# Second expert layer: full tiles for each tile's fullest expert, 128-token blocks for the rest

## The chip, the cores and the metric

The kernel runs on one core of one Trainium2 chip. The metric is the device time of one execution in microseconds (us). Engines are called by the names of the profile: PE (TensorE, with PEld for its weight loads), DVE (VectorE), ACT (ScalarE), POOL (GpSimd) and SP (SyncE, which here only issues DMAs).

## What is computed

Three layers follow each other: a delta-rule attention, a dense layer with a squared ReLU, and a mixture of experts. The change is in the last one:

```python
# N, D, E, F = 3072, 384, 8, 1024
logits = normalised(x) @ normalised(expert_emb).T / tau
expert_idx = np.argmax(logits, axis=1)
gate_w = softmax(logits)[np.arange(N), expert_idx]
for e in range(E):
    mask = expert_idx == e
    h = np.maximum(x[mask] @ w1[e], 0.0)
    out[mask] = gate_w[mask, None] * (h @ w2[e])
```

Each of the 3072 tokens goes to one expert. Evaluated on the inputs that it draws by default, the reference sends 3071 tokens to expert 7 and one to expert 5; that one lies in block 10, which is the third block of tile 2.

## The kernel before, in words

**Tiling.** The 3072 tokens are 6 tiles of 512, and each tile is 4 blocks of 128. Every product of float32 numbers is made as three products of rounded parts (`three`, L1542): a number is split into a high part (ACT, a copy that rounds to fp32r) and a low part (DVE or POOL, the difference), and high x high, high x low and low x high are added in PSUM.

**Items.** The expert layer runs as a list of items, one for each pair of a tile and an expert that has tokens in it. An item is always a full tile: all 512 tokens go through the expert's weights, and the result is added to the rows of `acc` with a gate per token (`coef`) that is zero for tokens of other experts. PE's part (`item`, L1647) has 8 steps up and 8 steps down, the down steps two behind (LAG). A step up is 9 matmuls of 512 columns into `hid[f % 4]`; a step down is, for each of the 4 blocks, 3 matmuls of 384 columns into `out[n]`. ACT makes the high part of the hidden values (L1268), DVE the low part (L1469). At the end DVE adds the four blocks to `acc` (L1507) and SP stores the 512 rows (L1097).

**The weights of the next item** are loaded and split inside the current item: SP issues eight DMAs (L1082, L1086), each after the part of the raw buffer that it overwrites has been split; ACT makes high parts (L1259, L1262), POOL the low part of w1 (L1172) and DVE that of w2 (L1463), each part after the down step that read the old weights in its place. So they also do this for an item that follows the last one and is never run. The next item's tokens are split before the current item ends, ahead of the additions on DVE's queue (L1498).

**The list.** The first five items are unrolled with a fixed tile each (`EARLY = 5`) and take the lowest expert that has tokens in it. The remaining pairs, those of tile 5 included, are ranked by a scan, turned into columns by small matmuls on PE (L1638, L1643) and matched against an iota, so that `item_e` and `item_t` list them; a run-time loop (Fori) over them is on every engine. These routing steps of DVE stand in between its steps of the items 0 to 4, those of PE at the first down step of each (`routing`, L1624).

**Order.** Each engine works its own instruction list in the written order, with semaphores between them.

Of the kernel before, what the change touches and what calls it, by code (L numbers as in the profile page):

```python
# [929 lines left out]
def moe_and_experts(nc, xT, w_in, w_out, s_in, b_in, expert_emb, tau_in, w1, w2, x2T, result):  # L930
# [9 lines left out]
    P = 128  # L940
# [4 lines left out]
    T = 512  # L945
# [3 lines left out]
    PAIRS = NT * E  # L949
# [8 lines left out]
    with ExitStack() as ctx:  # L958
# [12 lines left out]
        with nc.sbuf_tensor("m_late_weights", [P, KF - KE, 4, DM], F32R) as late_weights:  # L971
# [18 lines left out]
        logit, shifted, expd, is_best, place, chosen, coef = (  # L990
            sb(n, [P, NB, E]) for n in ("logit", "shifted", "expd", "is_best", "place", "chosen", "coef"))
        e_iota_i = sb("e_iota_i", [P, E], I32)
        e_iota, e_iota_m = sb("e_iota", [P, E]), sb("e_iota_m", [P, E])
        counts, flags, ranks, keys = (sb(n, [1, PAIRS]) for n in ("counts", "flags", "ranks", "keys"))
        early_place, early_first = sb("early_place", [1, EARLY, E]), sb("early_first", [1, EARLY])
        early_one, early_e = sb("early_one", [1, EARLY, E]), sb("early_e", [1, EARLY])
        zeros = sb("zeros", [1, PAIRS])
        n_iota_i = sb("n_iota_i", [PAIRS, PAIRS], I32)
        n_iota_c = sb("n_iota_c", [PAIRS, PAIRS])
        match = sb("match", [PAIRS, PAIRS])  # L1000
        tile_f, expert_f = (sb(n, [1, PAIRS]) for n in ("tile_f", "expert_f"))
        pair_col, key_col = sb("pair_col", [PAIRS, 2]), sb("key_col", [PAIRS, 1])
        t_iota_i, x_iota_i = sb("t_iota_i", [1, PAIRS], I32), sb("x_iota_i", [1, PAIRS], I32)
        rest_f = sb("rest_f", [1, 1])
        n_items = sb("n_items", [1, 1], I32)
        item_e, item_t = sb("item_e", [1, EARLY + PAIRS + 1], I32), sb("item_t", [1, EARLY + PAIRS + 1], I32)
# [15 lines left out]
        shifted_at, chosen_at, keys_at, match_at = (10, 31), (14, 35), 45, 47  # L1022
# [25 lines left out]
        def _(sp):  # L1048
# [39 lines left out]

            def expert_of(j):
                return sp.value_load(item_e[0:1, bass.ds(j, 1)], min_val=0, max_val=E - 1)  # L1090

            def tile_of(j):
                return sp.value_load(item_t[0:1, bass.ds(j, 1)], min_val=0, max_val=NT - 1)

            def store(j, t):
                sp.wait_ge(e["acc_ready"], SUB * (j + 2))
                sp.dma_start(result.rearrange("(b p) d -> p b d", p=P)[:, bass.ds(t * SUB, SUB), :],  # L1097
                             acc[:, bass.ds(t * SUB, SUB), :]).then_inc(e["stored"], 16)
# [7 lines left out]
            for j in range(EARLY):  # L1106
                if j + 1 < EARLY:
                    load_x(j + 1, j + 1)
                    load_w(j + 1, expert_of(j + 1))
                else:  # L1110
                    sp.wait_ge(s["x2_stored"], 16 * NT)
                    sp.wait_ge(r["items_ready"], 1)
                    load_x(EARLY, tile_of(EARLY))
                    load_w(EARLY, expert_of(EARLY))
                store(j, j)
            n = sp.value_load(n_items[0:1, 0:1], min_val=EARLY + 1, max_val=EARLY + PAIRS)
            with sp.Fori(EARLY, n) as j:
                t = tile_of(j)
                load_x(j + 1, tile_of(j + 1))
                load_w(j + 1, expert_of(j + 1))  # L1120
                store(j, t)
            sp.wait_ge(e["stored"], n * 16 + 16)
# [3 lines left out]
        def _(gp):  # L1126
# [6 lines left out]
            nc.gpsimd.iota(n_iota_i[:, :], pattern=[[1, PAIRS]], base=1, channel_multiplier=0).then_inc(s["made"], 1)  # L1133
            nc.gpsimd.iota(t_iota_i[:, :].rearrange("p (t e) -> p t e", e=E), pattern=[[1, NT], [0, E]], base=0,
# [47 lines left out]
            for j in range(EARLY):  # L1182
                for f in range(KE):
                    split_w1(j + 1, f)
# [545 lines left out]
```

## Time and profile before

| | |
|---|---|
| time, 3 runs | 1055.18 median, 1055.18 to 1058.17 us |
| the profiled execution | span 1057.6 us; its own time is the largest of the three runs as far as the span tells (1058.17 us, 0.6 above the span) |
| busy: PE, PEld | 1002.4 us (95%), 867.3 us (82%) |
| busy: DVE, ACT, POOL | 575.1 us (54%), 494.1 us (47%), 332.4 us (31%) |
| chain that ended last | PE 57% of the span, no other engine above 2% |
| attention | about 0 to 385 us |
| dense layer | about 397 to 808 us |
| items | seven, from about 808 us to the end |

The busy time of PE is the time in which at least one matmul is in flight. Matmuls overlap, so the distance between the starts of two is shorter than the duration of one; the distance ("pitch") is what a sum has to use.

### The profile page before, as it was taken

How to read it: one execution, taken by the hardware profiler on the slowest of the kernel's cores; microseconds unless marked ns; L12 is line 12 of the kernel's file. 1: busy time of each engine (PE TensorE's matmuls, PEld its weight loads, DVE VectorE, ACT ScalarE, POOL GpSimd, SP SyncE). 2: the span in 40 equal slices, each digit the busy share in tenths (PEclk: the TensorE clock that was granted, in tenths of full speed). 3: DMA queues.
4: the chain of work that ended last, by engine and by line, in shares of the span. 5: the costliest groups of instructions: out<-in, count | busy, mean ns of one | idle time of the engine just before them, and what ended most of it. 6: DMA issues, size and time to landing. Idle time of an engine off the chain costs nothing.

```text
span 1057.6 us, 26808 instructions
## 1 busy us (share of the span) xinstructions
PE 1002.4 (95%) x10997; PEld 867.3 (82%) x10997; DVE 575.1 (54%) x1067; ACT 494.1 (47%) x1007; POOL 332.4 (31%) x300
## 2 busy tenths in 40 slices
PE   3799999999999849999999999999999999999997
PEld 3699998999999737887878878878786988898986
DVE  3576777777677627544343443433456355554555
ACT  2566666666666425433343333433335343343333
POOL 4655665556655400020020100200204612231223
PEclk9699999999999988999999999999999999999999
DMA  6323332333320026010010100100117055225532
GB/s 148 67 60 83 73 65 63 73 83 83 82 69 18 18 91 215 10 60 1 1 59 0 59 0 0 59 0 0 60 49 250 2 179 178 87 94 179 179 119 90
DMA packets 135818, 79.51 MB, mean 75 GB/s; under 512 B 78840, under 2 KB 126464, under 8 KB 135712
## 3 DMA queue, kind: packets, MB, share of 16 engines
q1 hardware_dynamic: 133312, 73.27, 24.4%
q10 hardware_dynamic: 2400, 4.72, 1.2%
q8 instruction: 80, 1.31, 0.5%
q14 instruction: 26, 0.21, 0.1%
HBM read 63.03 MB, written 14.94 MB: 74 GB/s over the span
## 4 chain that ended last, share of the span: by engine, by line
PE 57%; DVE 2%; ACT 2%; issue 1%; DMA 1%; DVEq 0%; ACTq 0%; SPq 0%
PE m_out L1544 29%; PE m_hid L1544 27%; ACT m_x_f L1243 1%; DVE m_act_r L1442 1%; PE m_out L1564 1%; DMA m_raw<-in_moe_w_in_dram 1%; DVE m_ex_lo L1458 1%; PE m_out L1574 0%; DVE m_g_lo L1445 0%; ACT m_g_hi L1226 0%; ACT m_act_r L1223 0%; DVE m_early_weights L1463 0%; ACT m_early_weights L1262 0%; ACTq L1245 0%; ACT m_early_weights L1259 0%
## 5 line engine op out<-in xcount | busy, mean ns | idle before, releaser
L1442 DVE SCALAR_TENSOR_TENSOR m_act_r<-m_act_r,m_sb_col 128x512 f32<-128x512 f32 x96 | 81.0, 844 | 137.5 <-ACT m_act_r L1223 137.3
L1172 POOL TENSOR_TENSOR m_early_weights<-m_raw,m_early_weights 128x384 fp32r<-128x384 f32 x64 | 71.0, 1113 | 220.7 <-ACT m_early_weights L1259 220.2
L1158 POOL TENSOR_TENSOR m_sq<-m_x_f 128x512 f32<-128x512 f32 x18 | 20.1, 1132 | 324.7 <-ACT m_x_f L1243 323.9
L1223 ACT ACTIVATE m_act_r<-m_hid 128x512 f32<-128x512 f32 x96 | 57.1, 595 | 135.3 <-PE m_hid L1544 135.3
L1226 ACT ACTIVATE m_g_hi<-m_act_r,m_sb_col 128x512 fp32r<-128x512 f32 x96 | 69.6, 725 | 101.8 <-DVE m_act_r L1442 101.8
L1544 PE MATMUL m_out<-m_early_weights,m_g_hi 128*128 128x384 f32 x448 | 115.5, 339 | 0.0
L1445 DVE SCALAR_TENSOR_TENSOR m_g_lo<-m_act_r,m_sb_col,m_g_hi 128x512 fp32r<-128x512 f32 x96 | 72.2, 752 | 76.1 <-ACT m_g_hi L1226 76.1
L1544 PE MATMUL m_hid<-m_x_hi,m_early_weights 128*128 128x512 f32 x288 | 97.8, 401 | 15.2 <-DVE m_x_lo L1331 15.2
L1544 PE MATMUL m_hid<-m_ex_hi,m_early_weights 128*128 128x512 f32 x336 | 111.2, 392 | 0.9 <-DVE m_ex_lo L1458 0.9
L583 DVE TENSOR_TENSOR a_resid_b<-a_vb,a_solve 128x384 bf16<-128x384 f32 x144 | 78.2, 552 | 54.4 <-PE a_solve L810 31.9
L1544 PE MATMUL m_out<-m_g_hi,m_early_weights 128*128 128x512 f32 x288 | 97.1, 391 | 1.1 <-DVE m_g_lo L1445 1.1
L1544 PE MATMUL m_hid<-m_x_hi,m_late_weights 128*128 128x512 f32 x288 | 96.6, 389 | 0.0
L1544 PE MATMUL m_out<-m_g_hi,m_late_weights 128*128 128x512 f32 x288 | 94.5, 389 | 0.0
L1268 ACT ACTIVATE m_g_hi<-m_hid 128x512 fp32r<-128x512 f32 x56 | 33.2, 597 | 123.9 <-PE m_hid L1544 123.9
L1544 PEld LDWEIGHTS m_out<-m_early_weights,m_g_hi 128*128 128x128 f32 x448 | 82.1, 189 | 5.0 <-issue 1.6
L1469 DVE SCALAR_TENSOR_TENSOR m_g_lo<-m_hid,m_g_hi 128x512 fp32r<-128x512 f32 x56 | 38.6, 690 | 87.1 <-ACT m_g_hi L1268 86.7
L1544 PEld LDWEIGHTS m_hid<-m_x_hi,m_early_weights 128*128 128x128 f32 x288 | 55.3, 192 | 31.2 <-issue 18.7
L1544 PE MATMUL m_out<-m_early_weights,m_g_lo 128*128 128x384 f32 x224 | 75.6, 337 | 0.0
L385 ACT ACTIVATE a_delta<-a_solve 128x384 bf16<-128x384 f32 x120 | 58.6, 491 | 33.9 <-PE a_solve L787 33.9
L1544 PEld LDWEIGHTS m_hid<-m_ex_hi,m_early_weights 128*128 128x128 f32 x336 | 63.1, 188 | 13.3 <-POOL m_early_weights L1172 1.2
L810 PE MATMUL a_solve<-a_delta,a_l_hi 128*128 128x48 bf16 x960 | 64.6, 183 | 2.4 <-ACT a_delta L385 0.8
L1544 PE MATMUL m_hid<-m_ex_lo,m_early_weights 128*128 128x512 f32 x168 | 66.1, 393 | 0.0
(212 smaller groups left out, 2392.8 us busy)
## 6 DMA issues: line engine op xcount, KB each, us to landing
m_raw<-in_moe_w_dram SPq DMA_DIRECT2D x64, 384.0 KB, 7.0
a_b_rows<-in_beta_dram SPq DMA_DIRECT2D x48, 128.0 KB, 3.2
m_x_raw<-x2T_scratch SPq DMA_DIRECT2D x8, 768.0 KB, 4.6
out_dram<-m_acc SPq DMA_DIRECT2D x7, 768.0 KB, 3.6
a_k_raw<-in_k_dram SPq DMA_DIRECT2D x24, 192.0 KB, 3.3
a_q_raw<-in_q_dram SPq DMA_DIRECT2D x48, 96.0 KB, 2.8
a_v_raw<-in_v_dram SPq DMA_DIRECT2D x24, 192.0 KB, 4.0
xT_scratch<-a_y_T SPq DMA_DIRECT2D x48, 96.0 KB, 2.1
```

The lines of the kernel that those rows point to most:

```text
L385: nc.scalar.activation(delta[:, it, gs(HG * hf + i), :], heads(d_bank(i)[:, 0:H * D], D), ACT.Copy).then_inc(sg["d_out"][i], 1)
L583: nc.vector.tensor_tensor(split(resid_b, g), split(vb, g), sum_bank(i)[:, :, :, 0:D] .rearrange("c p r d -> c r p d"), ALU.subtract).then_ ...
L810: last = nc.tensor.matmul(sum_bank(i)[:, h % HP, half(h), 0:D], part[:, g * H + h, :], delta[:, it, g * H + h, :], start=False, stop=True, ...
L1158: nc.gpsimd.tensor_tensor(sq[:, min(k, 1), :], x2_f[:, k, :], x2_f[:, k, :], ALU.mult).then_inc(s["x2_sq"], 1)
L1172: nc.gpsimd.tensor_tensor(w1_part(1, f), w1_raw[:, :, c], f32(w1_part(0, f)), ALU.subtract).then_inc(e["w1_lo_ready"], 1)
L1223: nc.scalar.activation(act_r[:, f % RING, :], hid[f % RING][:, :], ACT.Relu).then_inc(s["relu_ready"], 1)
L1226: nc.scalar.activation(g_hi[:, f % RING, :], act_r[:, f % RING, :], ACT.Identity, bias=sb_col[:, 1:2]).then_inc(s["g_hi_ready"], 1)
L1268: nc.scalar.activation(g_hi[:, f % RING, :], hid[f % RING][:, :], ACT.Relu).then_inc(e["h_hi_ready"], 1)
L1442: nc.vector.scalar_tensor_tensor(out=rr, in0=rr, scalar=sb_col[:, 0:1], in1=rr, op0=ALU.mult, op1=ALU.mult).then_inc(s["sq_ready"], 1)
L1445: nc.vector.scalar_tensor_tensor(out=g_lo[:, f % RING, :], in0=rr, scalar=sb_col[:, 1:2], in1=f32(g_hi[:, f % RING, :]), op0=ALU.add, op1= ...
L1469: nc.vector.scalar_tensor_tensor(out=g_lo[:, f % RING, :], in0=hid[f % RING][:, :], scalar=0.0, in1=f32(g_hi[:, f % RING, :]), op0=ALU.max ...
L1544: i = nc.tensor.matmul(o, a, b, start=first and n == 0, stop=last and n == len(pairs) - 1)
```

## The change

Every tile, the sixth too, gets one unrolled full item with its fullest expert (by count, the lowest of equals). What is left is listed as pairs of a 128-token block and an expert (up to 24 x 8 = 192), and a run-time loop works them as small items: all three engines' parts then go over 128 tokens only. The weights of a small item are split inside that item (high, low, up step by up step), and so are its tokens. No full item splits for a small one: the last full item splits nothing ahead. The routing steps are wider (192 places in place of 48) and more (a maximum per tile, a tile number from the block number). Gates of small items come from `coef`, with one more block of zeros for an empty list; the loop runs at least once. SP issues nothing for an item after the last. The stores: each full tile once, then after each small item the rows of the one before, at last the block alone.

```diff
-    PAIRS = NT * E
+    REST, HALF = NB * E, NB * E // 2
...
+            def load_rest_x(j, b):
+                sp.wait_ge(e["x_lo_ready"], KD * (j + 1))
+                sp.dma_start(x_raw[:, :, 0:P], x2T.rearrange("(k p) t -> p k t", p=P)[:, :, bass.ds(b * P, P)]
...
+            with sp.Fori(0, n) as k:
+                load_rest_x(NT + k, rest_of(rest_block, k + 1, NB - 1))
+                load_w(NT + k, rest_of(rest_e, k + 1, E - 1))
+                t = rest_of(rest_tile, k, NT - 1)
+                sp.wait_ge(e["acc_ready"], SUB * (NT + 1) + k)
+                store(t)
+            b = rest_of(rest_block, n, NB - 1)
+            sp.wait_ge(e["acc_ready"], SUB * (NT + 1) + n)
+            sp.dma_start(result.rearrange("(b p) d -> p b d", p=P)[:, bass.ds(b, 1), :], acc[:, bass.ds(b, 1), :]
...
# ScalarE
+            def rest_item(j):
+                split_item_tokens(j, P)
+                for f in range(KE + LAG):
+                    if f < KE:
+                        split_item_weights(j, f)
+                    if f >= LAG:
+                        hidden_high(j, f - LAG, P)
...
# VectorE, routing
+            def fullest_expert(a, b):
+                e_row = e_iota_m[0:1, :].unsqueeze(1).to_broadcast([1, b - a, E])
+                wide = lambda ap: ap[:, a:b].unsqueeze(2).to_broadcast([1, b - a, E])
+                step(nc.vector.tensor_reduce(tile_most[:, a:b], tile_counts[:, a:b, :], AX.X, ALU.max))
+                step(nc.vector.tensor_tensor(tile_best[:, a:b, :], tile_counts[:, a:b, :], wide(tile_most), ALU.is_ge))
+                step(nc.vector.tensor_tensor(tile_place[:, a:b, :], tile_best[:, a:b, :], e_row, ALU.mult))
+                step(nc.vector.tensor_reduce(tile_first[:, a:b], tile_place[:, a:b, :], AX.X, ALU.min))
+                step(nc.vector.tensor_scalar_add(tile_e[:, a:b], tile_first[:, a:b], float(E)))
+                nc.vector.tensor_copy(item_e[:, a:b], tile_e[:, a:b]).then_inc(r["first_ready"], 1)
+                step(nc.vector.tensor_tensor(tile_one[:, a:b, :], wide(tile_first), e_row, ALU.is_equal))
+                for t in range(a, b):
+                    own = flags[:, t * SUB * E:(t + 1) * SUB * E].rearrange("p (n e) -> p n e", e=E)
+                    last = nc.vector.tensor_tensor(own, own, tile_one[:, t, :].unsqueeze(1).to_broadcast([1, SUB, E]), ALU.is_gt)
+                step(last)
...
# VectorE, in the fifth item (rest_items): twelve steps on one row of 192 in place of four
# VectorE
+            def rest_item(k):
+                j = NT + k
+                split_item_tokens(j, P)
+                ex = dve.value_load(rest_e[0:1, bass.ds(k + 1, 1)], min_val=0, max_val=E - 1)
+                g = dve.value_load(rest_gate[0:1, bass.ds(k + 1, 1)], min_val=0, max_val=NB)
+                b = dve.value_load(rest_block[0:1, bass.ds(k + 1, 1)], min_val=0, max_val=NB - 1)
+                dve.wait_ge(e["acc_ready"], SUB * (NT + 1) + k)
+                nc.vector.tensor_copy(gate_now[:, 0:1], coef[:, bass.ds(g, 1), bass.ds(ex, 1)].rearrange("p n a -> p (n a)")
+                                      ).then_inc(e["gate_ready"], 1)
+                for f in range(KE + LAG):
+                    if f < KE:
+                        split_w2(j, f)
+                    if f >= LAG:
+                        hidden_low(j, f - LAG, P)
+                dve.wait_ge(e["down_mm"], KE * (j + 2) + RING)
...
# TensorE, routing
-                    nc.tensor.matmul(rt[0:PAIRS, 0:1], keys[:, :], ones[0:1, 0:1], start=True, stop=True
-                                     ).then_inc(r["key_mm"], 1)
+                    for c in range(2):
+                        i = nc.tensor.matmul(rt[0:HALF, c:c + 1], keys[:, c * HALF:(c + 1) * HALF], ones[0:1, 0:1],
+                                             start=True, stop=True)
...
                     for n in range(2):
-                        i = nc.tensor.matmul(rt[0:1, n * PAIRS:(n + 1) * PAIRS], pair_col[:, n:n + 1], match[:, :],
-                                             start=True, stop=True)
+                        for c in range(2):
+                            i = nc.tensor.matmul(rt[0:1, n * REST:(n + 1) * REST], pair_col[:, c, n:n + 1], match[:, c, :],
+                                                 start=c == 0, stop=c == 1)
...
# TensorE
+            def rest_item(k):
+                j = NT + k
+                pe.wait_ge(e["x_lo_ready"], KD * (j + 2))
+                for step in range(KE + LAG):
+                    f = step
+                    if f < KE:
+                        pe.wait_ge(e["h_lo_ready"], KE * j + f + 1)
+                        pe.wait_ge(e["w1_lo_ready"], KE * (j + 1) + f + 1)
+                        for n in range(KD):
+                            a_hi, a_lo = (chunk(f)[:, part, n * P:(n + 1) * P] for part in (0, 1))
+                            x_hi_part, x_lo_part = ex_hi[:, n, 0:P], ex_lo[:, n, 0:P]
+                            i = three(hid[f % RING][:, 0:P], ((a_hi, x_hi_part), (a_hi, x_lo_part), (a_lo, x_hi_part)),
+                                      n == 0, n == KD - 1)
+                        i.then_inc(e["up_mm"], 1)
+                    f = step - LAG
+                    if f >= 0:
+                        pe.wait_ge(e["h_lo_ready"], KE * j + f + 1 + RING)
+                        pe.wait_ge(e["w2_lo_ready"], KE * (j + 1) + f + 1)
+                        if f == 0:
+                            pe.wait_ge(e["acc_ready"], SUB * (NT + 1) + k)
+                        a_hi, a_lo = (h[:, f % RING, 0:P] for h in (g_hi, g_lo))
+                        w_hi, w_lo = w2_part(0, f), w2_part(1, f)
+                        i = three(out[0][:, 0:DM], ((a_hi, w_hi), (a_hi, w_lo), (a_lo, w_hi)), f == 0, f == KE - 1)
+                        i.then_inc(e["down_mm"], 1)
...
-            for j in range(EARLY):
-                item(j, static=True)
+            for j in range(NT):
+                item(j)
             pe.wait_ge(r["items_ready"], 1)
-            n = pe.value_load(n_items[0:1, 0:1], min_val=EARLY + 1, max_val=EARLY + PAIRS)
-            with pe.Fori(EARLY, n) as j:
-                item(j)
+            n = pe.value_load(n_rest[0:1, 0:1], min_val=1, max_val=REST)
+            with pe.Fori(0, n) as k:
+                rest_item(k)
```

## Rows read from the trace of the kernel before

**Rows 1.** The page, part 2: busy tenths and granted clock in 40 slices.
```profile
PE   3799999999999849999999999999999999999997
PEclk9699999999999988999999999999999999999999
```
**Rows 2.** The page, part 6: DMA issues, KB each, median us to landing.
```profile
m_raw<-in_moe_w_dram SPq DMA_DIRECT2D x64, 384.0 KB, 7.0
m_x_raw<-x2T_scratch SPq DMA_DIRECT2D x8, 768.0 KB, 4.6
out_dram<-m_acc SPq DMA_DIRECT2D x7, 768.0 KB, 3.6
...
xT_scratch<-a_y_T SPq DMA_DIRECT2D x48, 96.0 KB, 2.1
```
**Rows 3.** Chain of waits in order of time, 975 to 1058 us: start, us, what.
```profile
999.51 2.08 PE m_hid L1544 x9
1001.59 2.10 PE m_out L1544 x12
...
1013.97 2.94 DVE m_ex_lo L1458 x2
...
1017.14 6.40 PE m_hid L1544 x27
```
**Rows 4.** Timeline of ACT, end of the sixth item: start, us, what, [idle before <-releaser].
```profile
1010.00 0.60 ACT L1268 ACTIVATE m_g_hi<-m_hid 128x512 fp32r<-128x512 f32 x1 [2.76 <-PE m_hid L1544]
1011.33 1.66 ACT L1252 ACTIVATE m_ex_hi<-m_x_raw 128x512 fp32r<-128x512 f32 x3
...
1016.27 0.52 ACT L1259 ACTIVATE m_early_weights<-m_raw 128x384 fp32r<-128x384 f32 x1 [1.14 <-PE m_out L1544]
```
**Rows 5.** Timelines of DVE and POOL, single rows from 796 to 1054 us.
```profile
796.44 1.89 DVE L1458 TENSOR_TENSOR m_ex_lo<-m_x_raw,m_ex_hi 128x512 fp32r<-128x512 f32 x3
...
862.02 0.56 DVE L1463 TENSOR_TENSOR m_early_weights<-m_raw,m_early_weights 128x384 fp32r<-128x384 f32 x1
...
1006.90 1.02 POOL L1172 TENSOR_TENSOR m_early_weights<-m_raw,m_early_weights 128x384 fp32r<-128x384 f32 x1 [3.17 <-ACT m_early_weights L1259]
...
1007.27 1.06 DVE L1463 TENSOR_TENSOR m_early_weights<-m_raw,m_early_weights 128x384 fp32r<-128x384 f32 x1
...
1013.24 0.17 DVE L1496 COPY m_gate_now<-m_coef 128x4 f32 x1 [0.71 <-issue]
...
1051.30 2.18 DVE L1507 SCALAR_TENSOR_TENSOR m_acc<-m_out,m_gate_now,m_acc 128x384 f32 x4
```
**Rows 6.** Timeline of PE: short float32 matmuls, and the matmuls after a stall.
```profile
81.80 1.14 PE L770 MATMUL a_solve<-a_state,a_kbqT 128*128 128x128 f32 x8
...
816.51 1.79 PE L1564 MATMUL m_out<-m_x_f,m_router_w 128*32 128x512 f32 x6 [2.55 <-DVE m_g_lo L1469]
...
852.55 0.95 PE L1574 MATMUL m_out<-m_select,m_routes 96*128 96x8 f32 x8
```
**Rows 7.** Groups of PEld by shape: xcount | busy us, mean ns.
```profile
L1544 PEld LDWEIGHTS m_hid<-m_ex_hi,m_early_weights 128*128 128x128 f32 x336 | 63.1, 188 | 13.3 <-POOL m_early_weights L1172 1.2
```
**Rows 8.** Line 770 of the attention: xcount, duration ns min/median/max.
```profile
L770 PEld LDWEIGHTS a_solve<-a_state,a_kbqT x192: 187/192/333, 44.4 to 366.4; 128*128 128x128 f32 x192
L770 PE MATMUL a_solve<-a_state,a_kbqT x192: 275/275/561, 44.4 to 366.6; 128*128 128x128 f32 x192
```
**Rows 9.** Stretches of 1 us after the stall of rows 6: busy by engine, granted PEclk, DMA share, GB/s.
```profile
816.00:817.00 1.00, 0.49 (x3) 0.15 (x6) 1.00 (x2) 0.00 (x0) 1.00 (x2) 0.85 0.74 246
...
819.00:820.00 1.00, 1.00 (x4) 1.00 (x4) 0.64 (x2) 0.00 (x0) 0.92 (x2) 0.50 0.28 99
820.00:821.00 1.00, 1.00 (x7) 1.00 (x7) 0.00 (x0) 0.00 (x0) 0.92 (x2) 0.94 0.08 16
```
**Rows 10.** Timelines of DVE and PE: routing steps inside items.
```profile
888.56 0.25 DVE L1401 TENSOR_TENSOR_SCAN m_ranks<-m_flags,m_zeros 1x48 f32<-1x48 f32 x1
...
955.17 0.33 PE L1643 MATMUL m_out<-m_match,m_pair_col 48*1 48x48 f32 x4
```

More of the change, by code:

```diff
@@ L1288, in _ @@
                 split_item_weights(0, f)
-            for j in range(EARLY):
-                item(j, with_route=j == 1)
+            for j in range(NT):
+                item(j)
             act.wait_ge(r["items_ready"], 1)
-            n = act.value_load(n_items[0:1, 0:1], min_val=EARLY + 1, max_val=EARLY + PAIRS)
-            with act.Fori(EARLY, n) as j:
-                item(j)
+            n = act.value_load(n_rest[0:1, 0:1], min_val=1, max_val=REST)
+            with act.Fori(0, n) as k:
+                rest_item(NT + k)
         @block.vector
@@ L1419, in other_items @@
                 dve.sem_inc(s["rt_out"], 1)
+                step(nc.vector.tensor_copy(rest_gate[:, 1:], rest_rows[:, 0, :]))
+                step(nc.vector.tensor_scalar_min(rest_rows[:, 1, :], rest_rows[:, 0, :], float(NB - 1)))
+                step(nc.vector.tensor_copy(rest_block[:, 1:], rest_rows[:, 1, :]))
+                step(nc.vector.tensor_scalar(rest_rows[:, 2, :], rest_rows[:, 1, :], float(SUB), None, ALU.is_ge))
+                for t in range(2, NT):
+                    step(nc.vector.scalar_tensor_tensor(out=rest_rows[:, 2, :], in0=rest_rows[:, 1, :], scalar=float(t * SUB),
+                                                        in1=rest_rows[:, 2, :], op0=ALU.is_ge, op1=ALU.add))
@@ L1526, in _ @@
             dve.sem_inc(e["stored"], 16)
-            for j in range(EARLY):
+            for j in range(NT):
                 if j == 0:
                     dve.wait_ge(r["first_ready"], 1)
-                item(j, j, zeroed=j == 0)
-            n = dve.value_load(n_items[0:1, 0:1], min_val=EARLY + 1, max_val=EARLY + PAIRS)
-            with dve.Fori(EARLY, n) as j:
+                if j == EARLY:
+                    dve.wait_ge(r["first_ready"], 2)
                 item(j)
+            n = dve.value_load(n_rest[0:1, 0:1], min_val=1, max_val=REST)
+            with dve.Fori(0, n) as k:
+                rest_item(k)
         @block.tensor
@@ L1637, in routing @@
                     pe.wait_ge(r["ch"], keys_at)
[L1638 to L1639 removed]
+                    for c in range(2):
+                        i = nc.tensor.matmul(rt[0:HALF, c:c + 1], keys[:, c * HALF:(c + 1) * HALF], ones[0:1, 0:1],
+                                             start=True, stop=True)
+                    i.then_inc(r["key_mm"], 1)
                 if j == 4:
```

242 lines of the change are left out of this document (123 added, 119 removed).

## The prediction, made before the changed kernel was run

> **What bounds the kernel now.** I read the page first: in the slices PE is busy at 9 tenths or more from the third slice on, with two dips and the last slice, and the granted clock is full except around those dips [rows 1]. PE alone makes the chain that ended last. So a change pays only as far as it takes work from PE or gives PE a wait. Then the table of DMA issues: `acc` was stored 7 times and tokens were loaded 8 times [rows 2], so the list had seven items, and one set of tokens and weights was fetched for an eighth that never ran. There are six tiles: exactly one tile had two experts. Next the chain in order of time: inside an item PE alternates 9 matmuls up in 2.08 us and 12 down in 2.10 us with nothing between [rows 3]. That is a pitch of 0.231 us at 512 columns and 0.175 us at 384 columns, and 8 x 4.18 = 33.4 us an item. The timeline of ACT gives the end of the sixth item: a weight split that waited for PE's last product starts at 1016.27 [rows 4]; I call that moment T0 = 1016.2. What follows T0 in the kernel before is 1057.6 - 1016.2 = 41.4 us: a stall of about 1 us, in which DVE still makes the next tokens' low parts (from 1013.97), until PE resumes at 1017.14 [rows 3], 33.4 us of PE, additions until 1051.30 + 2.18 = 1053.5 [rows 5], and 4.1 us until the store has landed and the core ends.
>
> **The change, part by part.**
>
> Up to T0 the six full items keep their work. The sixth, now unrolled, no longer waits for the list. What is added before T0 are routing steps. On PE: the products of line 1643 were 2, recorded as 4, of 48 columns, in 0.33 us [rows 10]; they become 4, so 8 records, of 192 columns. A float32 record of 128 columns has a pitch of 0.124 us (worked out below), so 192 take about 0.17 and 8 of them 1.3 us: +1.0 us. The doubled products of one column, here and at the router's weights, add 0.3. PE has no slack, so this counts whole: **+1.3 us** (bounds 0.5 and 2.0). On DVE: about 6 more steps in the last dense tile, 6 more in the third item and 8 more in the fifth, each between 0.15 and 0.4 us, the scan on 192 places perhaps four times its 0.25 [rows 10]: 1.5 to 4 us at a time, queued ahead of the next low part. The down step that needs this part comes two steps later, and a step is 4.2 us, so PE covers them; without that cover the dearest would cost 1 to 3 us. Weights for item 0 are loaded some 0.7 us later, which ACT's slack in those steps takes up. I count nothing.
>
> After T0 comes one small item. Its terms, in the order of the path:
>
> (a) Start. PE may not begin before DVE has split the tokens, and that now stands behind the four additions. About 0.1 us, four additions 2.18 us [rows 5], three low parts of 128 columns. Three of 512 columns take 1.89 us, 0.63 each, and one of 384 takes 0.56 [rows 5], so one of 128 takes about 0.2. With semaphores: **3.0 us** in which PE idles (bounds 2.7 and 3.8). ACT and POOL are ahead: their splits of the first three weight chunks need only down steps already done, and lie beside the 2 x 2.1 us of the last two down steps.
>
> (b) PE's work. Eight down steps now have 3 matmuls of 384 columns: 8 x 3 x 0.175 = 4.2 us. Eight up steps have 9 matmuls of 128 columns, 72 in all. No row shows an fp32r matmul of 128 columns. From below: 512 against 384 columns differ by 0.056 us per 128, so columns alone would give 0.06. From above: a plain float32 matmul of 128 columns makes two records: 192 for 96 products (24 calls of `state_read` with 4 each), [rows 8]. Eight records take 1.14 us [rows 6] and one is in flight for 0.275 [rows 8], so (1.14 - 0.275) / 7 = 0.124 each and 0.25 for a product. Between: eight float32 records with 8 columns take 0.95 us, a pitch of 0.10 to 0.11 [rows 6]. With hardly a column to stream, this must be the weight load. The fp32r load is as long (188 ns, [rows 7], against 192, [rows 8]) but comes once per product (336 = 7 x 48). So I take the load as the limit and, between 0.105 and 0.124, **0.112**: 72 x 0.112 = 8.1 us. Together **12.2 us**, 1.53 a step.
>
> Do the others keep up? Per step ACT has two weight copies (0.52 each, [rows 4], overlapping somewhat) and a 128-column ReLU (0.60 at 512 columns; some 0.3): 1.1 to 1.3 us. POOL has 1.02 [rows 5]. DVE 0.56 to 1.06 for w2, the longer beside POOL [rows 5], and 0.3 for the low part: at most 1.4. All are below 1.53, though not by much, and PE's lag of two steps (3 us) covers the chain from ACT through POOL (about 2 us). Three register loads ahead of the gate cost DVE about 1 us (two show 0.71, [rows 5]), beside PE's first two up steps. Loads of weights are issued at the start of the sixth item, 33 us ahead, and land in 7.0 us each [rows 2].
>
> (c) Clock. A stall of 2.55 us before 816.51 [rows 6] was followed by half clock (1.2 GHz), from late in the stretch 816 to 817 until early in 820 to 821 [rows 9]. Some 3.2 us at half rate lose **1.6 us**. The stall of (a) is longer, so I count the same; bounds 0, and a clock that stays low through the item, another 9 us or so.
>
> (d) End. One addition in place of four, 0.75 us. The last store is 192 KB: 96 KB land in 2.1 and 768 KB in 3.6 us [rows 2], so about 2.5, and 3.0 in place of 4.1 us to the end. The tile's own store, issued after (a), is long landed.
>
> Sum after T0: 3.0 + 12.2 + 1.6 + 0.75 + 3.0 = 20.55, against 41.4: 20.85 saved. Less 1.3 of routing: 19.5 us. The profiled execution would go from 1057.6 to 1038.1. Its span is near the largest of the three runs; taken from their median the time is 1055.2 - 19.5 = 1035.7, rounded to **1036**.
>
> On whether a weight load hides: by the 0.056 us per 128 columns above, 384 columns alone take 0.169, and the pitch is 0.175 [rows 3]; a load of 0.105 on top would make 0.27. The Trainium skill (TensorE: Matmul & The Clock Gate, "The mechanism") says that a weight load overlaps with matmuls in flight only where it goes to another group of rows; here each one takes all 128 rows. By this rule the load would be added to each short product, the second rival below. The trace is against it for 384 columns.
>
> **The rivals.**
>
> Short fp32r products cost what plain float32 ones cost. For it: nothing here streams fp32r below 384 columns, and the mode could be given up for short ones. Against it: the count of records and the equal load. 72 x (0.25 - 0.112) = 9.9 us more; a single record as long as that of 512 columns (0.231) gives 8.6. Time 1045.
>
> Loads that don't hide behind short matmuls. The pitch becomes 0.105 + 0.056 = 0.16, 72 x 0.05 = 3.5 us more. For it: 128 columns may be too short to cover a load. Against it: eight float32 records of 128 columns kept 0.124. Time 1039.
>
> The clock stays at 1.2 GHz through the small item, since PE streams less densely there. 12.2 us of work take twice as long: 12.2 - 1.6 = 10.6 us more, 1046. Against it: in the attention PE's matmuls are shorter still, and the clock is full [rows 1].
>
> **Slower than before**: the number of small items. Seven pairs of tile and expert say that one tile has a second expert, but not in how many of its blocks. Each further block costs start, work and addition, 3.0 + 12.2 + 0.75 = 16 us. Two blocks would leave 3.5 us of gain, and from the third on the change loses (12.5 us, 1068; four blocks 1084). Against it stands the reference: on its drawn inputs a single token goes to the other expert. The same side is reached where half clock meets plain float32 cost: 8 x (9 x 0.5 + 3 x 0.35) = 44 us of work, 1066 or so.
>
> That the change doesn't do what it says would show as seven full items; the counts of the reference leave no room for it.
>
> **How the numbers follow.** The forecast has a chance of 0.64 (its own range 1032 to 1040: pitch 0.105 to 0.124, clock loss 0 to 1.6, starts up to 3.8), float32 cost 0.20, unhidden loads 0.05, low clock 0.06, more blocks or both mishaps together 0.05. The range 1031 to 1047 takes in the first four and leaves out one small case and their tails. About 0.3% (3 us) is what a measurement can tell. All cases but the last are faster: 0.94; within 3 us 0.02 (two blocks); slower 0.04.
>
> **What would show it.** Six stores of 768 KB and one of 192 KB; 72 products of 128 columns in `m_hid`, whose pitch decides between 0.06, 0.11, 0.16 and 0.25; a stall of PE near 3 us after the sixth item, released by the low token part; half clock for about 3 us behind it; PE, and not POOL or DVE, busy in each step of the small item; about 20.5 us from the end of the sixth item to the end. The forecast is wrong if the steps are paced by the splits, if routing delays an item, or if the small item takes over 20 us of PE's time.

## The result and the profile after

The changed kernel takes 1048.57 us (median of 4 runs, 1046.12 to 1048.98), the kernel before beside it 1056.63: a ratio of 0.9911, 95% interval 0.9896 to 0.9925. It is faster by about 8 us, where 19.5 were forecast, and the time lies above the range. A second set of runs gave 1048.56 against 1057.98.

The list is what was forecast. Transfers of the changed kernel (KB each, median us to landing): six full stores and a single small one, and one load of 128 tokens.

```profile
out_dram<-m_acc SPq DMA_DIRECT2D x6, 768.0 KB, 4.5
...
m_x_raw<-x2T_scratch SPq DMA_DIRECT2D x1, 192.0 KB, 3.0
out_dram<-m_acc SPq DMA_DIRECT2D x1, 192.0 KB, 1.9
```

The slices of its page, to be held against [rows 1]: the granted clock now ends in a 5, and a slice is 26 us, so for most of the last one TensorE ran at 1.2 GHz.

```profile
PE   4799999999999857999999999999999999999998
...
PEclk9899999999999988999999999999999999999995
```

PE's timeline at the small item (start, duration, what, and in brackets the wait before it):

```profile
1015.35 0.34 PE L1611 MATMUL m_out<-m_early_weights,m_g_lo 128*128 128x384 f32 x1
1018.78 0.32 PE L1611 MATMUL m_hid<-m_ex_hi,m_early_weights 128*128 128x128 f32 x1 [3.09 <-DVE m_ex_lo L1498]
...
1019.05 0.39 PE L1611 MATMUL m_hid<-m_ex_hi,m_early_weights 128*128 128x128 f32 x2
...
1019.38 0.39 PE L1611 MATMUL m_hid<-m_ex_hi,m_early_weights 128*128 128x128 f32 x2
...
1021.25 0.63 PE L1611 MATMUL m_hid<-m_ex_hi,m_early_weights 128*128 128x128 f32 x2
...
1021.89 0.63 PE L1611 MATMUL m_hid<-m_ex_hi,m_early_weights 128*128 128x128 f32 x2
```

The wait is the forecast stall: 3.09 us, released by the low token part. From 1019.05 to 1019.38 three products of 128 columns start, a pitch of 0.11 us, as forecast. From 1021.25 to 1021.89 again three, but now 0.213 each. The stretches of 2 us (PE busy, granted clock, DMA share, GB/s) say why:

```profile
1016.00:1018.00 2.00, 0.00 (x0) 1.00 0.00 0
1018.00:1020.00 2.00, 1.22 (x11) 1.00 0.44 163
1020.00:1022.00 2.00, 2.00 (x15) 0.71 0.64 230
1022.00:1024.00 2.00, 2.00 (x10) 0.50 0.00 0
...
1038.00:1040.00 2.00, 2.00 (x8) 0.50 0.00 0
```

The clock fell some 2 us after PE resumed and stayed at 0.50 (1.2 GHz) to the end of the item, though PE was busy without a break. The chain of waits shows what a step cost (start, us, what):

```profile
1024.02 1.81 PE m_hid L1611 x9
1025.83 1.07 PE m_out L1611 x3
...
1037.35 3.00 PE m_out L1611 x9
...
1040.66 0.62 DVE m_acc L1574
```

A step is 1.81 + 1.07 = 2.88 us where 1.53 was forecast. PE, not the splits, sets it: ACT and POOL sit idle in each step until PE, or what follows it, releases them. ACT's and POOL's timelines:

```profile
1025.87 0.28 ACT L1280 ACTIVATE m_g_hi<-m_hid 128x128 fp32r<-128x128 f32 x1 [1.78 <-PE m_hid L1611]
```
```profile
1026.64 1.00 POOL L1185 TENSOR_TENSOR m_early_weights<-m_raw,m_early_weights 128x384 fp32r<-128x384 f32 x1 [1.88 <-ACT m_early_weights L1272]
```

### The profile page after: what moved, and what is told of

It is laid out like the page before. It is cut to its first block, busy times and chain, and to the rows that moved or that the text cites. A ratio compares the mean times of both kernels' runs of the same rounds, so it can differ in the third digit from the quotient of the medians.

```text
span 1043.7 us, 26542 instructions
## 1 busy us (share of the span) xinstructions
PE 989.5 (95%) x10935; PEld 856.9 (82%) x10935; DVE 564.2 (54%) x1077; ACT 482.0 (46%) x988; POOL 323.9 (31%) x292
## 4 chain that ended last, share of the span: by engine, by line
PE 56%; ACT 2%; DVE 2%; DMA 1%; issue 1%; SPq 0%; ACTq 0%; DVEq 0%
PE m_out L1611 29%; PE m_hid L1611 25%; DMA m_raw<-in_moe_w_in_dram 1%; DVE m_act_r L1482 1%; ACT m_x_f L1256 1%; PE m_out L1633 1%; PE m_out L1643 0%; DVE m_g_lo L1485 0%; ACT m_g_hi L1239 0%; DVE m_early_weights L1350 0%; ACT m_act_r L1236 0%; ACT m_early_weights L1213 0%; ACTq L1258 0%; ACT m_early_weights L1275 0%; SPq L1061 0%
## 5 line engine op out<-in xcount | busy, mean ns | idle before, releaser
L1185 POOL TENSOR_TENSOR m_early_weights<-m_raw,m_early_weights 128x384 fp32r<-128x384 f32 x56 | 61.1, 1095 | 210.6 <-ACT m_early_weights L1272 210.0
L1611 PE MATMUL m_hid<-m_ex_hi,m_early_weights 128*128 128x512 f32 (+1 forms) x336 | 109.4, 389 | 3.1 <-DVE m_ex_lo L1498 3.1
L1611 PE MATMUL m_out<-m_early_weights,m_g_hi 128*128 128x384 f32 x400 | 106.9, 349 | 0.0
L1280 ACT ACTIVATE m_g_hi<-m_hid 128x512 fp32r<-128x512 f32 (+1 forms) x56 | 30.7, 553 | 135.2 <-PE m_hid L1611 135.2
L1508 DVE SCALAR_TENSOR_TENSOR m_g_lo<-m_hid,m_g_hi 128x512 fp32r<-128x512 f32 (+1 forms) x56 | 35.4, 633 | 87.4 <-ACT m_g_hi L1280 87.2
L1611 PEld LDWEIGHTS m_out<-m_early_weights,m_g_hi 128*128 128x128 f32 x400 | 75.3, 196 | 4.0 <-issue 1.2
L1611 PEld LDWEIGHTS m_hid<-m_ex_hi,m_early_weights 128*128 128x128 f32 x336 | 66.5, 204 | 13.8 <-issue 3.4
L1611 PE MATMUL m_out<-m_early_weights,m_g_lo 128*128 128x384 f32 x200 | 69.5, 347 | 0.0
L1611 PEld LDWEIGHTS m_out<-m_g_hi,m_early_weights 128*128 128x128 f32 x288 | 54.1, 188 | 15.4 <-issue 2.7
```

What stands on the lines that cost most here:

```text
L1185: nc.gpsimd.tensor_tensor(w1_part(1, f), w1_raw[:, :, c], f32(w1_part(0, f)), ALU.subtract).then_inc(e["w1_lo_ready"], 1)
L1280: nc.scalar.activation(g_hi[:, f % RING, 0:width], hid[f % RING][:, 0:width], ACT.Relu).then_inc(e["h_hi_ready"], 1)
L1508: nc.vector.scalar_tensor_tensor(out=g_lo[:, f % RING, 0:width], in0=hid[f % RING][:, 0:width], scalar=0.0, in1=f32(g_hi[:, f % RING, 0:wi ...
L1611: i = nc.tensor.matmul(o, a, b, start=first and n == 0, stop=last and n == len(pairs) - 1)
```

## The experiments

Two theories stood at first. **Thin** ("sparse", later A, in the expectations): products of 128 columns, each with its own weight load, are enough to bring the clock down and keep it there. **Wait** ("stall", later B): the 3 us in which PE idles bring it down, whatever comes next. In the edits below, `P` is 128.

**The same kernel again**, to have it beside the others.

> The changed kernel as it is, beside the kernels of this call. Both theories: 1046 to 1049 us, PE starts the small item some 3.1 us after the sixth item, the granted clock falls to half about 2 us later and stays there to the end; small item's products up at a pitch of 0.112 us until it falls and 0.213 after. About 2.9 us between two groups of times come from the first recovery of the clock at about 400 us, long before the change.

1048.56 us, ratio 0.9919 (0.9901 to 0.9936). In its profile the clock fell earlier, some 0.5 us after PE resumed at 1019.01 (0.87 in 1018 to 1020, then 0.50 in every stretch to 1042), and the span ended 29.4 us after the sixth item instead of 28.0. That is 1.4 of the 1.7 us by which the two profiles of this kernel differ (spans of 1045.4 and 1043.7); the expectation put the difference between runs at 400 us.

**Wider products.** Only the columns of the small item's up products change; 128 of the 256 are surplus and unused.

```diff
-                            x_hi_part, x_lo_part = ex_hi[:, n, 0:P], ex_lo[:, n, 0:P]
-                            i = three(hid[f % RING][:, 0:P], ((a_hi, x_hi_part), (a_hi, x_lo_part), (a_lo, x_hi_part)),
+                            x_hi_part, x_lo_part = ex_hi[:, n, 0:256], ex_lo[:, n, 0:256]
+                            i = three(hid[f % RING][:, 0:256], ((a_hi, x_hi_part), (a_hi, x_lo_part), (a_lo, x_hi_part)),
```

> The changed kernel, but the up products of the small item stream 256 columns in place of 128 (the added ones belong to no token of the item and aren't used). The stall before it stays. Theory 'sparse' (the clock falls because short products stream few columns for their weight loads): the clock is back at full some 3 to 4 us after PE resumes, products keep a pitch near 0.12 us, work 12.5 + 1.7 us in place of 21.5, so 7 us faster: about 1041.5. Theory 'stall' (the idle of PE ahead of the item lowers it, and once low it stays low until the end of the kernel): no change or slower, since at half clock 256 columns cost no less than 0.213 us: 1048 to 1050.

1038.27 us, ratio 0.9824 (0.9806 to 0.9843): twice the columns, and 10 us less. Stretches of PE as above:

```profile
1016.00:1018.00 2.00, 1.35 (x9) 0.85 0.51 188
1018.00:1020.00 2.00, 2.00 (x11) 0.50 0.57 205
1020.00:1022.00 2.00, 2.00 (x15) 0.80 0.00 0
1022.00:1024.00 2.00, 2.00 (x17) 1.00 0.00 0
```

The wait is there (3.09 us, ahead of 1016.65) and so is the fall, but the clock is back some 4 us later. At full clock the products keep a pitch of 0.12 us, hardly more than those of 128 columns:

```profile
1022.00 0.28 PE L1611 MATMUL m_hid<-m_ex_hi,m_early_weights 128*128 128x256 f32 x1
1022.12 0.28 PE L1611 MATMUL m_hid<-m_ex_lo,m_early_weights 128*128 128x256 f32 x1
1022.24 0.41 PE L1611 MATMUL m_hid<-m_ex_hi,m_early_weights 128*128 128x256 f32 x2
```

**Splits ahead.** The small item's tokens and weights are loaded and split inside the item before it, as for the full items; there is then a surplus item behind it that is loaded and split and not run. Its core:

```diff
             def rest_item(j):
-                split_item_tokens(j, P)
-                for f in range(KE + LAG):
-                    if f < KE:
-                        split_item_weights(j, f)
-                    if f >= LAG:
-                        hidden_high(j, f - LAG, P)
+                for f in range(KE):
+                    hidden_high(j, f, P)
+                    if f >= 3:
+                        split_item_weights(j + 1, f - 3)
+                split_item_tokens(j + 1, P)
+                for f in range(KE - 3, KE):
+                    split_item_weights(j + 1, f)
```

> The changed kernel, but weights and tokens of a small item are split inside the item before it, as the kernel before did for every item, so PE goes from the sixth item to the small one without a stall; 128 columns as in the change. Theory 'stall': the clock stays full to the end; 3.1 us of stall and 9.3 us of slow work go, about 1036.5. Theory 'sparse': the clock falls inside the small item, 2 to 5 us after its start; 3.1 us of stall go and the work takes 17 to 20 us in place of 21.5: 1042 to 1045.

> Both edits: no stall, and 256 columns. Both theories: full clock to the end, 12.5 us of work directly after the sixth item, about 1036 to 1037. If the clock falls here too, neither theory holds.

With 128 columns 1044.41 us (ratio 0.9885, 0.9865 to 0.9905), with 256 columns 1039.56 (0.9822, 0.9798 to 0.9846). The first looked like a proof of the thin theory, since the clock fell without the stall of 3 us. But its trace still had a wait of PE, 1.00 us two steps into the item, because DVE had four additions and three splits ahead of the first low part:

```profile
1017.67 1.00 PE L1614 MATMUL m_out<-m_early_weights,m_g_hi 128*128 128x384 f32 x2 [1.00 <-DVE m_g_lo L1512]
```
```profile
1016.00:1018.00 2.00, 1.00 (x8) 0.85 0.89 275
1018.00:1020.00 2.00, 2.00 (x10) 0.50 1.03 334
```

With 256 columns there was one of 0.74 us, 4 us into the item, and the clock stayed 1.00:

```profile
1021.57 0.61 PE L1614 MATMUL m_out<-m_early_weights,m_g_hi 128*128 128x384 f32 x2 [0.74 <-DVE m_g_lo L1512]
```

So the two theories were not yet told apart. In both runs the addition also came late, because register loads and the surplus item's tokens stood ahead of it: 2.8 and 3.8 us behind PE's last product, against 0.3 in the changed kernel.

**Splits ahead and no early wait.** From the kernel with splits ahead, DVE's order around the small item is changed: three splits go behind its first low parts, register loads into its fifth step, the surplus item's tokens behind the addition, and the count of small items is read ahead of the sixth item.

```diff
                 for f in range(KE):
                     hidden_low(j, f, P)
-                    if f >= 3:
+                    if f < 3:
+                        split_w2(j, KE - 3 + f)
+                    else:
                         split_w2(j + 1, f - 3)
+                    if f == 4:
+                        g, ex, b = fetch(k)
...
-                split_item_tokens(j + 1, P)
                 dve.wait_ge(e["down_mm"], KE * (j + 2) + RING)
```

> The changed kernel with three edits: the small item's weights and tokens are split inside the item before it, its up products stream 256 columns instead of 128 (128 of them are surplus and are not used), and VectorE's work around it is put in another order: the count of small items is read ahead of the sixth item, the last three splits of its down weights go behind its first three low parts, its register loads and the gate copy go into its fifth step, and the split of the next item's tokens goes behind the addition. Theory A (the clock follows how much the products stream per weight load, and the small item's time is then its products at full clock): the clock stays 1.00 through the item, no wait of TensorE over 0.3 us in it, the addition follows the last product by about 0.4 us instead of 3.8. Of the 20.7 us that the run with both edits took behind the end of the sixth item, 3.4 us at the end and 0.7 us at the start go: about 16.6 us, and the median near 1035 (1033 to 1038). Theory B (a wait of TensorE starts the fall): also full clock here, same time. If the register loads cost TensorE a wait in the fifth step, 1036.5.

> The same order of the work, with 128 columns in the small item's up products as in the changed kernel. Now TensorE meets no wait before the small item and none over 0.3 us in it. Theory A (sparse products alone bring the clock down): the clock still falls to 0.50 within about 2 to 4 us of the small item's start and stays there to its end, its products take about 20 us, about 22 us from the end of the sixth item to the end, median near 1040. Theory B (the wait of TensorE brought it down, and the thin stream only kept it down): the clock stays 1.00, the products take 13.8 us, about 16 us, median near 1034.5.

256 columns: 1037.08 us, ratio 0.9794 (0.9781 to 0.9808). 128 columns: **1036.32 us**, ratio 0.9796 (0.9781 to 0.9811). The two can't be told apart, and they are the fastest versions of all. What matters is the clock with 128 columns, PE's stretches (here busy PE, PEld, DVE, ACT, POOL, then clock, DMA share, GB/s):

```profile
1016.00:1018.00 2.00, 2.00 (x19) 2.00 (x19) 1.62 (x4) 1.22 (x3) 1.01 (x1) 1.00 0.50 164
1018.00:1020.00 2.00, 2.00 (x18) 2.00 (x18) 2.00 (x7) 0.56 (x2) 0.00 (x0) 1.00 0.92 293
...
1024.00:1026.00 2.00, 2.00 (x17) 2.00 (x16) 0.60 (x1) 1.57 (x5) 1.20 (x2) 1.00 1.08 363
```

The thin products ran at full clock from the first to the last. The thin theory falls: without a wait ahead they keep the clock, for 14 us. The first waits come late, for low parts held up by the register loads and splits, and with 3 us left no fall followed before PE was done:

```profile
1027.36 0.62 PE L1624 MATMUL m_out<-m_early_weights,m_g_hi 128*128 128x384 f32 x2 [0.41 <-DVE m_g_lo L1512]
...
1029.43 0.62 PE L1624 MATMUL m_out<-m_early_weights,m_g_hi 128*128 128x384 f32 x2 [0.62 <-DVE m_g_lo L1512]
```

**Dense products behind the wait**: the changed kernel with `0:512` in place of `0:P`; 384 columns are surplus.

> The changed kernel as it is, with the small item's up products streaming all 512 columns of the block's tile instead of 128 (384 of them are surplus and not used); its down products stay one block of 384 columns. Theory A (dense products win the clock back): the stall of 3.1 us at the start stays, the clock falls with it for 2 to 4 us and is 1.00 behind that; at full clock 96 up products of 0.23 us and 24 down products of 0.175 us take 22.1 + 4.2 = 26.3 us, with the stall and the tail about 33 us from the end of the sixth item, and a median near 1052: four times the columns for about 4 us more than the changed kernel's 28.1. Theory B (the stall alone sets the clock for the item): the clock stays 0.50 as in the changed kernel and the products take over 45 us: median near 1072.

1047.75 us, ratio 0.9897 (0.9882 to 0.9912): four times the columns in no more time than the changed kernel takes (1048.56). The wait is the same, and the clock doesn't fall at all in the profiled run:

```profile
1021.57 0.49 PE L1611 MATMUL m_hid<-m_ex_hi,m_early_weights 128*128 128x512 f32 x1 [3.09 <-DVE m_ex_lo L1498]
```
```profile
1018.00:1020.00 2.00, 0.48 (x3) 1.00 0.00 0
1020.00:1022.00 2.00, 0.43 (x2) 1.00 0.04 16
1022.00:1024.00 2.00, 2.00 (x11) 1.00 1.02 371
```

The wait theory had already lost with 256 columns, where the clock came back behind the same wait. As the clock didn't fall here, this run shows no recovery, only that the same wait need not be followed by a fall. The expectation had miscounted: a small item has 8 x 9 = 72 up products and not 96, so PE's work at full clock is 72 x 0.231 + 24 x 0.175 = 20.8 us, and 21.0 were measured (1021.57 to 1042.6). Set right, it says 5.5 us less for the first theory, about 1046.5. The second would have 2 x 20.8 = 41.6 us of products in place of the 21.5 of the changed kernel (below): some 1068. What is left is a third theory, **both** (C in the expectations): a wait starts the fall, and thin products behind it keep the clock down. Against it stands a fourth (D): the splits inside the small item made it slow, and the wait counts only by its length.

**The wait put back.** From the kernel of 1036.32 us one thing is changed: where DVE splits the small item's tokens. In the first kernel that is behind the sixth item's four additions, in the second (shown here) behind the first of them.

```diff
-                split_item_tokens(j + 1, T if j + 1 < NT else P)
+                if j + 1 < NT:
+                    split_item_tokens(j + 1)
...
                     nc.vector.scalar_tensor_tensor(out=rows, in0=out[n_sub][:, 0:DM], scalar=gate_now[:, n_sub:n_sub + 1],
                                                    in1=rows, op0=ALU.mult, op1=ALU.add).then_inc(e["acc_ready"], 1)
+                    if j + 1 == NT and n_sub == 0:
+                        split_item_tokens(NT, P)
```

> The kernel of the run before with 128 columns and no wait of TensorE (1036.3 us), with one thing put back: the low parts of the small item's tokens are split behind the sixth item's four additions again, so that TensorE waits about 2.7 us (2.2 of additions, 0.5 of low parts) ahead of the small item. Weights stay split ahead. Theory C (it takes both: a wait of TensorE starts the fall, and 128-column products behind it keep the clock down; the dense 512-column products behind the same wait kept 1.00): the clock falls within some 2 us of the small item's start to 0.50 and stays; the products take about 20 us instead of 13.8; median near 1036.3 + 2.7 + 6.5 = 1045.5. Theory D (the splits of the weights inside the item were what kept it slow in the changed kernel, and the wait matters only for its length): clock 1.00, median near 1039.

> As the other one, but the three low parts go behind the first of the four additions instead of the fourth: TensorE waits about 1.1 us ahead of the small item instead of 2.7. Theory C, if any wait will do: the clock falls too and the median is near 1036.3 + 1.1 + 6.5 = 1044. If only a longer wait starts the fall: clock 1.00, median near 1037.5. The run with the weights ahead and a wait of 1.0 us two steps into the item fell to 0.50, which speaks for the first.

Behind the fourth: 1048.10 us, ratio 0.9908 (0.9893 to 0.9923). Behind the first: 1046.20, 0.9888 (0.9873 to 0.9903). PE's wait and stretches, first kernel, then second:

```profile
1020.45 0.32 PE L1627 MATMUL m_hid<-m_ex_hi,m_early_weights 128*128 128x128 f32 x1 [3.09 <-DVE m_ex_lo L1502]
```
```profile
1020.00:1022.00 2.00, 1.55 (x10) 0.76 0.13 39
1022.00:1024.00 2.00, 2.00 (x11) 0.50 0.54 164
...
1040.00:1042.00 2.00, 2.00 (x8) 0.50 0.02 4
```
```profile
1018.71 0.32 PE L1627 MATMUL m_hid<-m_ex_hi,m_early_weights 128*128 128x128 f32 x1 [2.31 <-DVE m_ex_lo L1502]
```
```profile
1018.00:1020.00 2.00, 1.29 (x12) 1.00 0.05 14
1020.00:1022.00 2.00, 2.00 (x12) 0.51 0.50 145
...
1038.00:1040.00 2.00, 2.00 (x7) 0.50 0.01 4
```

A wait of 3.09 us cost 1048.10 - 1036.32 = 11.8 us: itself, and 8.7 for the clock. (By the medians of the spans, 1046.3 and 1033.9, it cost 12.4; the time outside the span differs between the two kernels, of which more below.) One of 2.31 us (I had put it at 1.1; three low parts took 1.48 us there) cost 9.9, so 7.6 for the clock. So one edit, with the weights split ahead in all three kernels, decides whether the clock stays up or is down for the item: behind an early wait it was down, without one it stayed up. That thin products are needed to keep it down rests on the run with 256 columns, which differs from the changed kernel by the width alone. The fourth theory falls: with the splits inside the item (1048.56) and without them (1048.10) the time is about the same once the wait is there.

**The surplus item's splits last**: from the kernel of 1036.32 us, DVE's splits of down weights for the item that isn't run go behind the addition.

```diff
                     if f < 3:
                         split_w2(j, KE - 3 + f)
-                    else:
-                        split_w2(j + 1, f - 3)
...
                 split_item_tokens(j + 1, P)
+                for f in range(KE - 3):
+                    split_w2(j + 1, f)
```

> The fastest kernel so far (128 columns, no wait of TensorE) with VectorE's splits of the down weights of the next, surplus item behind the addition instead of inside the item. There its last three low parts came at 1027.0, 1027.7 and 1029.1 because of 3 us of register loads and the next item's splits of 0.55 to 1.3 us between them, and TensorE waited 0.41 and 0.62 us and the addition came at 1030.5. Without the splits the low parts follow each other by about 0.4 us: products end about 1.0 to 1.5 us sooner, median near 1035.2; if the splits behind the addition (some 4 us of VectorE) end after the last store has landed, they give 0.5 to 1 us of that back and it stays at 1036.

1038.91 us, ratio 0.9821 (0.9807 to 0.9834), 2.6 us slower, a miss. PE's waits in the item are gone, but two other things set the end. The sixth item's store, on SP's timeline, and DVE's timeline:

```profile
1023.32 0.41 SPq L1106 DMA_DIRECT2D out_dram<-m_acc  x1
```
```profile
1030.98 0.62 DVE L1583 SCALAR_TENSOR_TENSOR m_acc<-m_out,m_gate_now,m_acc 128x384 f32 x1 [2.49 <-DMA out_dram<-m_acc]
1031.51 1.86 DVE L1502 TENSOR_TENSOR m_ex_lo<-m_x_raw,m_ex_hi 128x128 fp32r<-128x128 f32 x3
1033.30 2.42 DVE L1507 TENSOR_TENSOR m_early_weights<-m_raw,m_early_weights 128x384 fp32r<-128x384 f32 x5
```

The addition waits until the sixth item's store has landed. SP issues that store only behind the eight loads of the surplus item's weights, at 1023.3, and it takes 7.5 us beside them, against 3.6 for the same store in the changed kernel, which has no such loads. In the kernel of 1036.32 us it was issued at 1022.6, took 7.5 us too and landed just before the addition at 1030.55, so products that end sooner could gain nothing there. The splits then end at 1035.7, with the span at 1036.0. This accounts for the gain that didn't come. By the two profiles 0.9 us of the loss lies before the end of the sixth item; that isn't explained, and kernels that are alike up to there differ by as much (first addition of the sixth item at 1017.52 with 256 columns and at 1016.38 with 128, both in the order without an early wait).

All together, by what stands ahead of the small item and how wide its up products are:

| PE's wait | columns | granted clock in the small item | median, us |
|---|---|---|---|
| 3.09, at its start (changed kernel) | 128 | 0.50 from 2 us on, to the end | 1048.56 |
| 3.09, at its start, weights ahead | 128 | 0.50 to the end | 1048.10 |
| 2.31, at its start | 128 | 0.50 to the end | 1046.20 |
| 1.00, two steps in | 128 | 0.50 to the end | 1044.41 |
| 0.41 and 0.62, in the last 3 us | 128 | 1.00 | 1036.32 |
| 3.09, at its start | 256 | 0.50 for about 3 us, then 1.00 | 1038.27 |
| 0.74, some steps in | 256 | 1.00 | 1039.56 |
| 0.41 and 0.61, in the last 3 us | 256 | 1.00 | 1037.08 |
| 3.09, at its start | 512 | 1.00 | 1047.75 |

In two of these profiles (waits of 2.31 and 1.00 us) the clock was back 0.3 to 0.5 us before PE's last product ended.

The clock column comes from one profile each. Every execution, profiled or not, also has a mean granted clock over its span: 0.968 to 0.977 in the 20 executions of the kernels in the first four rows, and 0.979 to 0.985 in the 26 of the other five rows and of the kernel with the surplus splits last. The two groups don't overlap, which fits a long stretch at half clock in every execution with 128 columns and an early wait, and in no other. A fall of 3 us in the small item is too short for this mean to show.

## Why the prediction missed

Its steps, against the profile of the changed kernel:

- **Routing, +1.3 us on PE.** The first additions of the fourth and fifth item are 34.93 us apart, 1.14 more than before, and those of the third and fourth 33.96, 0.24 more: +1.4 in all. The cost sits where it was put:

```profile
953.49 1.46 PE L1715 MATMUL m_out<-m_match,m_pair_col 96*1 96x192 f32 x8
```

  These are the 8 records for which 1.3 was estimated, against 0.33 us in [rows 10]. DVE's routing steps cost nothing; the scan over 192 places took 0.55 us, twice and not four times its 0.25.
- **(a) The start, 3.0 us.** Measured 3.09, with the releaser named.
- **(b) PE's work, 12.2 us at full clock.** The pitches of 0.11 and 0.175 us hold wherever the clock is full. In the kernel with the surplus splits last, which has no wait of PE in the item, the products run from 1017.2 to 1029.5: 12.3 us. The records don't double, so plain float32 cost is out. So are unhidden loads, which would have made it 0.16. Between 128 and 256 columns the pitch goes only from 0.11 to 0.12 us, and with 128 columns PEld is busy all the time (2.00 of 2.00 us in the stretches above): this fits the load as the limit, with the columns beside it, as the prediction took it. Against the rule that a load hides only towards another group of rows (the Trainium skill, TensorE: Matmul & The Clock Gate, "The mechanism") this is a second row, beside that of 384 columns.
- **(c) The clock, 1.6 us.** This step failed. It took the length of the fall from another place: behind a stall of 2.55 us the clock came back in some 3 us [rows 6, 9]. There the products that follow are of 384 and 512 columns. Here they are of 128, and behind a wait they didn't win the clock back in 19 us. PE's work with the clock took 1018.78 to 1040.33, 21.5 us instead of 12.2 + 1.6 = 13.8: 7.7 us of the miss in this profile, 9 in the second one.
- **(d) The end, 0.75 + 3.0 us.** From PE's last product (1040.33) to the end of the span (1043.7): 3.4 us.

After the sixth item that makes 28.0 us against 20.55, and 29.4 in the second set. The whole account, for the second set: 41.4 - 29.4 = 12.0 us gained behind the sixth item, 1.4 lost to routing. One loss stood in no step: in this set the time of a run exceeds its span by 1.7 to 1.8 us for the kernel before and by 2.5 to 3.2 for the changed one, 1.1 us more (2.4 to 2.7 for the changed one in the first set). 12.0 - 1.4 - 1.1 = 9.5, and the medians differ by 9.4. What makes the time outside the span grow was not tried. The single profile of after starts its items 1.9 us earlier than that of before (first addition at 844.67, before 846.59). That lead is there already at the first product of the dense layer (396.46 against 398.56), so it comes from ahead of the layer that the change works in; the account above leaves it out.

The case that came true was a rival, "the clock stays at 1.2 GHz through the small item", put at 1046 us and given 0.06. Its mechanism was half right: the thin products do keep a fallen clock down, but they did not bring it down where no early wait stood ahead of them. What was held against it was that the attention's matmuls are shorter still and its clock is full [rows 1]. That misread the row: its second slice, 26 to 53 us, has a 6, and so the prediction's "full except around those dips" is not right either. The kernel before, PE's stretches in the attention (here busy PE, clock, DMA share, GB/s):

```profile
30.00:32.00 2.00, 1.70 (x49) 0.91 0.04 8
32.00:34.00 2.00, 1.64 (x45) 0.50 0.00 0
...
46.00:48.00 2.00, 2.00 (x12) 0.50 0.48 141
48.00:50.00 2.00, 2.00 (x23) 0.82 0.32 64
```

PE had waited 1.82 us ahead of 28.55. The clock fell at about 31.6 and was back only at about 48.7, some 17 us later, while PE ran almost only products of 8 to 128 columns, with waits of up to 0.52 us among them until 43.8 and none behind that. So a long stretch at half clock behind a wait and small products stood in the trace of before, next to the short fall of [rows 9] that the prediction took for its price. The better comparison also lay in step (a) itself: the prediction had a long wait and thin products next to each other and priced the clock from a place with dense ones. A chance of 0.3 to 0.4 for the low clock, with the range up to 1050, would have been in order.

On waits the Trainium skill (TensorE: Matmul & The Clock Gate, "HAM oscillation — how this bites in real kernels") says that a burst behind a long enough gap in PE's work starts throttled. The traces agree in part. With 128 columns every wait of 1.00 us or more in the item's first steps had a fall to 0.50 at it or up to 2 us behind it; in the changed kernel the first products behind the wait still ran at full clock, for 2 and 0.5 us in its two profiles. With 512 columns the same 3.09 us was followed by no fall in the item. So in this kernel a gap by itself did not decide.

## What to carry to other kernels

When a tail is cut down to small products, price the clock together with the wait ahead of it: look which products follow the wait, and take the length of the fall only from a place where products as thin followed. Then get rid of the wait, here by splitting the small item's inputs ahead and ordering DVE's queue so that the first low parts come in time: it was 2.3 to 3.1 us long and cost 10 to 12. Where the wait can't go, surplus columns beside the same weight loads can be cheaper than none: 256 columns in place of 128 saved 10 us behind the wait of 3.09 us, and nothing where the early wait was gone (1037.08 against 1036.32).

## What the hardware showed unexpectedly

- A product of 128 columns and one of 256 cost nearly the same, 0.11 and 0.12 us at full clock and 0.213 both at half: half of the columns are free. That the weight load sets this pitch fits (PEld is busy throughout), but the load was not varied.
- The same stall isn't always followed by a fall. Behind the 2.55 us in the first item the clock fell in the profile of before [rows 9]; in those of the first run with 256 columns and of the first one with splits ahead, the same stall (ahead of 814.05 and 814.21) left it at 1.00. In the small item with 128 columns and a wait ahead, all five profiles had the fall (changed kernel twice, weights ahead with 1.00, 2.31 and 3.09 us). Why one stall is followed by a fall and another not stays open, and with it whether the 512-column run owes its full clock to its products alone.
- Loads that nobody needs aren't free beside a store that somebody does: 768 KB took 7.5 us to land beside the surplus item's loads and 3.6 without them, and the next addition to the same rows waited for it.
